# Attention and two MLPs on one core: weights loaded one block a step, P split ahead of keys and queries, tables from four operations, and transposes between the MLP's matmuls

**Profile.** How to read it: one execution, slowest core, us unless ns; L and a number is a source line. 1 busy time by engine, 2 the same in 40 slices (tenths; PEclk the granted TensorE clock), 3 DMA queues, 4 the chain that set the end, 5 groups by cost and what they waited for, 6 DMA issues and landing times.

```text
span 692.8 us, 9312 instructions
## 1 busy us (share of the span) xinstructions
PE 627.4 (91%) x2904; PEld 505.1 (73%) x2904; DVE 466.9 (67%) x983; ACT 364.0 (53%) x765; POOL 474.5 (68%) x604
## 2 busy tenths in 40 slices
PE   2887888888898888888999999999999999999996
PEld 1555677676676676666788888888888888888885
DVE  5672766666667666666422225988888888888884
ACT  3763444444454444444322226766677666776664
POOL 4677767777766766667776776767767767767652
PEclk9999999999999999999999999999999999999998
DMA  7986121212121212110132221000001000010001
GB/s 218 262 258 175 45 62 31 62 51 76 46 72 46 77 47 77 46 45 1 44 112 93 91 92 61 2 0 1 1 3 59 1 0 1 0 62 1 0 1 61
DMA packets 67798, 41.30 MB, mean 60 GB/s; under 512 B 13984, under 2 KB 62112, under 8 KB 67744
## 3 DMA queue, kind: packets, MB, share of 16 engines
q1 hardware_dynamic: 67744, 40.66, 20.3%
HBM read 37.49 MB, written 3.15 MB: 59 GB/s over the span
## 4 chain that ended last, share of the span: by engine, by line
PE 64%; DVE 19%; ACT 9%; issue 5%; POOL 2%; DMA 0%; DVEq 0%; ACTq 0%; SPq 0%; POOLq 0%
PE ps L599 30%; PE ps L630 26%; DVE k_lo L961 4%; ACT arena L730 4%; ACT kq_hi L749 3%; DVE kq_hi L964 3%; DVE pt_lo L977 3%; DVE ps L1008 3%; DVE arena L955 2%; PE ps L556 2%; POOL arena L418 1%; DVE stats L986 1%; PE ps L543 1%; PE ps L557 1%; PE ps L558 1%
## 5 line engine op out<-in xcount | busy, mean ns | idle before, releaser
L599 PE MATMUL ps<-xT_hi,wi_hi 128*128 128x512 f32 x384 | 153.6, 400 | 3.3 <-POOL wi_lo L399 2.6
L599 PE MATMUL ps<-xT_hi,wi_lo 128*128 128x512 f32 x384 | 150.7, 392 | 0.0
L599 PE MATMUL ps<-xT_lo,wi_hi 128*128 128x512 f32 x384 | 150.2, 391 | 0.0
L409 POOL TENSOR_TENSOR wo_lo<-w_raw,wo_hi 128x512 fp32r<-128x512 f32 x96 | 125.5, 1308 | 8.0
L399 POOL TENSOR_TENSOR wi_lo<-w_raw,wi_hi 128x512 fp32r<-128x512 f32 x96 | 124.1, 1293 | 7.9
L407 POOL TENSOR_SCALAR wo_hi<-w_raw 128x512 fp32r<-128x512 f32 x96 | 72.1, 751 | 46.2 <-PE ps L630 46.2
L418 POOL TENSOR_SCALAR arena<-arena,stats 128x256 f32<-128x256 f32 (+1 forms) x96 | 44.2, 466 | 82.1 <-DVE stats L988 81.8
L394 POOL TENSOR_SCALAR wi_hi<-w_raw 128x512 fp32r<-128x512 f32 x96 | 59.6, 620 | 52.8 <-PE ps L599 52.8
L1014 DVE TENSOR_TENSOR g_lo<-ps,g_hi 128x512 fp32r<-128x512 f32 x96 | 65.9, 687 | 33.0 <-ACT g_hi L813 32.6
L599 PEld LDWEIGHTS ps<-xT_hi,wi_hi 128*128 128x128 f32 x384 | 72.7, 189 | 17.3 <-POOL wi_lo L399 3.0
L813 ACT ACTIVATE g_hi<-ps 128x512 fp32r<-128x512 f32 x96 | 57.9, 603 | 52.0 <-DVE ps L1008 44.1
(11 more groups left out here) (85 smaller groups left out, 1200.5 us busy)
## 6 DMA issues: line engine op xcount, KB each, us to landing
w_raw<-in_moe_w_in_dram SPq DMA_DIRECT2D x32, 256.0 KB, 2.9
w_raw<-in_moe_w_out_dram SPq DMA_DIRECT2D x32, 256.0 KB, 3.1
arena<-in_k_dram SPq DMA_DIRECT2D x52, 112.0 KB, 2.5
arena<-in_q_dram SPq DMA_DIRECT2D x60, 64.0 KB, 2.3
arena<-in_v_dram SPq DMA_DIRECT2D x12, 256.0 KB, 3.6
out_dram<-arena SPq DMA_DIRECT2D x12, 256.0 KB, 2.3
arena<-in_v_dram SPq DMA_DIRECT2D x10, 192.0 KB, 2.9
arena<-in_k_dram SPq DMA_DIRECT2D x4, 448.0 KB, 5.2
```

Source lines behind the costliest of these rows:

```text
L409: pool.tensor_tensor(wo_lo[:, n % 2], src, wo_hi[:, n % 2].bitcast(F32), ALU.subtract).then_inc(wo_lo_done, 1)
L599: mm = pe.matmul(dst, ws[:, n % 2, w], xs[:, kd, tok], start=i == 0, stop=i == 3 * KD - 1)
```

**Starting point.**

| | before |
|---|---|
| median of 3 runs | 691.63 us (688.99 to 693.01) |
| profiled execution, its own time | 694.64 us |
| its span | 692.8 us |
| TensorE matmul busy | 627.4 us (91%) |
| VectorE, ScalarE, GpSimd busy | 466.9, 364.0, 474.5 us |
| TensorE busy in 0 to 80 us | 57.85 us |
| TensorE busy in each 40 us from 80 to 320 | 32.82 to 35.01 us (the stretch 160 to 204 is cut differently) |
| TensorE idle ahead of product_in, released by wi_lo | 2.6 us |
| DMA share in 20:40, 80:120, 120:160 | 0.92, 0.18, 0.23 |

**Task.**

```python
scores = scale * np.matmul(q, k.transpose(0, 1, 3, 2))
rel = pos[:, None] - pos[None, :]
is_global = pos[None, :] < int(n_global)
is_local = (rel >= 0) & (rel < int(n_local))
keep = is_global | is_local
dist = np.where(is_global & ~is_local, float(n_local), np.abs(rel).astype(np.float32))
bias = -slopes[:, None, None] * dist[None, :, :]
scores = np.where(keep, scores + bias[None], -1000000000.0)
a = np.exp(scores - np.max(scores, axis=-1, keepdims=True))
a = a / (np.sum(a, axis=-1, keepdims=True) + 1e-09)
x = np.matmul(a, v)                     # then (B*S, H*D)
h = x @ moe_w_in
x = np.maximum(0.01 * h, h) @ moe_w_out
h = x @ moe2_w_in
P = a0 + a1*h + a2*h**2 + a3*h**3
Q = 1.0 + abs(b0)*abs(h) + abs(b1)*h**2
out = (P / (Q + 1e-06)) @ moe2_w_out
```

**Patch.** Weight blocks: 5 are loaded early, then one block with each later pair's loads; the two halves of a block have semaphores of their own. GpSimd splits blocks 0 and 1 at the start. The distance tables come from four VectorE operations on one layout of 384 columns, with causality put in by GpSimd's affine_select; the flag is made on VectorE, and the scores of pairs 0 and 1 precede the branch. ScalarE and VectorE split P of pair j - 1 ahead of keys and queries of pair j. In a step TensorE does two matmuls of product_in (LEAD), the transposes, eight more, the values, and the last two; both heads' scores go to one PSUM bank. Left out below: the new semaphores, the branch for other counts, and unchanged lines.

```diff
@@ -38,8 +38,8 @@
     OVER = PAIRS - FIRST + 1
     W = 2 * P
     COUNTS_DONE = 4
-    FIRST_TILE_DONE = COUNTS_DONE + 8
-    OTHER_TILES_DONE = FIRST_TILE_DONE + 8
+    DISTANCES_DONE = COUNTS_DONE + 4
+    EARLY_WEIGHTS = 5
     assert H * D == DM and NGLOB + REACH == P and FIRST == NF
     SLOPES = [2.0 ** (-8.0 * (h + 1) / H) for h in range(H)]
     SCALE = float(D) ** -0.5
@@ -47,9 +47,9 @@
     def tile_of(i):
         return i // TPB, i % TPB
 
-    def s_bank(j):
-
-        return 2 * (j % 2) if j < AHEAD else 6
+    def s_slot(j, h):
+
+        return (2 * (j % 2) + h, 0) if j < AHEAD else (6, h * W)
 
     def p_bank(j):
 
@@ -129,8 +129,7 @@
         x_all = cut(12288, 2, P)
         kq_in = cut(3072 + 3 * KD * P, 2, 3 * W)
 
-        tmp = [w_raw[:, NF - 1 - i // 2, i % 2 * 512:(i % 2 + 1) * 512].rearrange("p (k w) -> p k w", k=2)
-               for i in range(6)]
+        tmp = [w_raw[:, NF - 1 - i // 2, i % 2 * 512:i % 2 * 512 + 3 * P] for i in range(6)]
 
         den = cut(1536, 3, 512)
         num = cut(3072, 3, 512)
@@ -274,53 +274,62 @@
                     sp.dma_start(v_in[p0:p0 + n, i % 2, half].rearrange("p (g c) -> p g c", g=KD),
                                  v[b_].rearrange("g s c -> s g c")[k0:k0 + n]).then_inc(v_in_s[i % 2], 16)
 
-            def load_weights(mlp, f):
-                w_in, w_out = ((w_in1, w_out1), (w_in2, w_out2))[mlp]
+            def load_weights_in(mlp, f):
+                w_in = (w_in1, w_in2)[mlp]
                 if mlp:
                     sp.wait_ge(wo_lo_done, STEPS - NF + f + 1)
                 sp.dma_start(w_raw[:, f, 0:512].rearrange("p (k c) -> p k c", k=KD),
                              w_in[:, f * P:(f + 1) * P].rearrange("(k p) c -> p k c", p=P)).then_inc(w_in_s[f], 16)
-                sp.dma_start(w_raw[:, f, 512:1024], w_out[f * P:(f + 1) * P, :]).then_inc(w_in_s[f], 16)
+
+            def load_weights_out(mlp, f):
+                w_out = (w_out1, w_out2)[mlp]
+                sp.dma_start(w_raw[:, f, 512:1024], w_out[f * P:(f + 1) * P, :]).then_inc(w_out_s[f], 16)
+
+            def load_weights(mlp, f):
+                load_weights_in(mlp, f)
+                load_weights_out(mlp, f)
 
...
 
             load_queries_and_keys(0)
             load_values(0)
+            load_weights_in(0, 0)
             load_queries_and_keys(1)
             load_values(1)
             sp.dma_start(rat_a, a.partition_broadcast(P)).then_inc(coef_in, 16)
             sp.dma_start(rat_b, b.partition_broadcast(P)).then_inc(coef_in, 16)
-            for f in range(3):
-                load_weights(0, f)
+            load_weights_in(0, 1)
             sp.wait_ge(flag_done, 1)
             fast = sp.value_load(flag[0:1, 0:1], min_val=0, max_val=1)
             with sp.If(fast > 0):
                 load_queries_and_keys(2)
-                for f in range(3, 5):
-                    load_weights(0, f)
+                load_weights_out(0, 0)
+                load_weights_out(0, 1)
                 load_values(2)
                 load_queries_and_keys(3)
-                for f in range(5, 8):
-                    load_weights(0, f)
+                load_weights(0, 2)
                 load_values(3)
                 load_queries_and_keys(4)
-                for f in range(8, 11):
-                    load_weights(0, f)
+                load_weights(0, 3)
                 load_values(4)
                 load_twice(AHEAD)
+                load_weights(0, 4)
                 sp.wait_ge(table_done, H)
-                for f in range(11, NF):
-                    load_weights(0, f)
                 load_values(TIL + 1)
                 for j in range(AHEAD + 1, PAIRS):
                     load_twice(j)
+                    f = j - AHEAD - 1 + EARLY_WEIGHTS
+                    if f < NF:
+                        load_weights(0, f)
                     if j % KD == 2 and j // KD + 1 < NT:
                         load_values(j // KD + 1)
...
@@ -357,19 +366,23 @@
             rel = tmp[0].bitcast(I32)
             key = tmp[1].bitcast(I32)
 
-            def line(dst, c0, c1, kind, base, step, per_row):
-                pool.iota(dst[:, kind, c0:c1], [[step, c1 - c0]], base=base,
+            def line(dst, c0, c1, base, step, per_row):
+                pool.iota(dst[:, c0:c1], [[step, c1 - c0]], base=base,
                           channel_multiplier=per_row).then_inc(iota_done, 1)
 
-
-            line(rel, 0, P, 0, FAR, 0, 0)
-            line(rel, P, W, 0, 0, -1, 1)
-            line(key, 0, P, 0, FAR, 0, 0)
-            line(key, P, W, 0, 0, 1, 0)
-            line(rel, 0, NGLOB, 1, FAR, 0, 0)
-            line(rel, NGLOB, W, 1, REACH, -1, 1)
-            line(key, 0, NGLOB, 1, 0, 1, 0)
-            line(key, NGLOB, W, 1, FAR, 0, 0)
+            def causal(c0, c1, base):
+                pool.affine_select(out=rel[:, c0:c1], in_=rel[:, c0:c1], compare_op=ALU.is_ge, fill=float(FAR), base=base,
+                                   pattern=[[-1, c1 - c0]], channel_multiplier=1).then_inc(iota_done, 1)
+
+            line(rel, 0, P, 0, -1, 1)
+            line(rel, P, P + NGLOB, FAR, 0, 0)
+            line(rel, P + NGLOB, 3 * P, REACH, -1, 1)
+            line(key, 0, P, 0, 1, 0)
+            line(key, P, P + NGLOB, 0, 1, 0)
+            line(key, P + NGLOB, 3 * P, FAR, 0, 0)
+            pool.wait_ge(iota_done, 6)
+            causal(0, P, 0)
+            causal(P + NGLOB, 3 * P, REACH)
 
             def split_v(j):
                 i, hp = divmod(j, KD)
@@ -401,6 +414,7 @@
 
             def split_w_out(n):
                 f = n % NF
+                pool.wait_ge(w_out_s[f], 16 * (n // STEPS + 1))
...
@@ -429,19 +443,13 @@
 
             def make_first_tables(hp):
                 for h in (2 * hp, 2 * hp + 1):
-                    pool.tensor_scalar(tables[0][:, h], tmp[5][:, 0, P:W], -SLOPES[h] / SCALE, 1.0,
+                    pool.tensor_scalar(tables[0][:, h], tmp[2][:, 0:P], -SLOPES[h] / SCALE, 1.0,
                                        ALU.mult, ALU.mult).then_inc(first_table_done, 1)
 
-            def flag_step(ins):
-
-                flag_chain[0] += 1
-                ins.then_inc(flag_steps, 1)
-                pool.wait_ge(flag_steps, flag_chain[0])
-
             def step(n, attend):
 
                 j = FIRST + n
-                if n + 1 < 2 * STEPS and not (attend and n == 0):
+                if 0 < n < 2 * STEPS - 1:
                     split_w_in(n + 1)
                 if 0 <= n - LAG + 1 < 2 * STEPS:
                     split_w_out(n - LAG + 1)
@@ -449,39 +457,35 @@
                     split_v(j)
                     scale_p(j)
 
-            flag_chain = [0]
-            pool.wait_ge(setup, COUNTS_DONE)
-            flag_step(pool.tensor_scalar(flag_test[:, 0:1], count[:, 0:1], float(NGLOB), None, ALU.is_le))
-            flag_step(pool.tensor_scalar(flag_test[:, 1:2], count[:, 1:2], 1.0, None, ALU.is_ge))
-            flag_step(pool.tensor_scalar(flag_test[:, 2:3], count[:, 1:2], float(REACH), None, ALU.is_le))
-            flag_step(pool.tensor_tensor(flag_test[:, 0:1], flag_test[:, 0:1], flag_test[:, 1:2], ALU.mult))
-            flag_step(pool.tensor_tensor(flag_test[:, 0:1], flag_test[:, 0:1], flag_test[:, 2:3], ALU.mult))
-            pool.tensor_copy(flag[:], flag_test[:, 0:1]).then_inc(flag_done, 1)
             pool.wait_ge(flag_done, 1)
             fast = pool.value_load(flag[0:1, 0:1], min_val=0, max_val=1)
             with pool.If(fast > 0):
-                pool.wait_ge(setup, FIRST_TILE_DONE)
+                pool.wait_ge(setup, DISTANCES_DONE)
                 for hp in range(KD):
                     make_first_tables(hp)
+                    if hp == 0:
+                        high_w_in(0)
+                low_w_in(0)
                 for s in range(AHEAD + 4):
                     if s < AHEAD:
                         scale_p(s)
+                    if s == 1:
+                        high_w_in(1)
+                    if s == 2:
+                        low_w_in(1)
                     if s >= 4:
                         split_early_x(s - 4)
-                    if s == 9:
-                        high_w_in(0)
-                    if s == 11:
-                        low_w_in(0)
-                split_w_in(1)
                 for n in range(OVER):
                     step(n, True)
...
@@ -499,21 +503,19 @@
                     pe.wait_ge(max_done, 2 * (j - 1))
                 for h in range(2):
                     r = slice(h * D, (h + 1) * D)
-                    pe.matmul(ps[:, s_bank(j) + h, c * P:W], q_in[r, i % 2, hp], k_in[r, i % 2, hp, c * P:],
+                    pe.matmul(ps[:, s_slot(j, h)[0], c * P:W], q_in[r, i % 2, hp], k_in[r, i % 2, hp, c * P:],
                               start=True, stop=True).then_inc(s_ready, 1)
 
             def scores(j):
 
                 c = half0(j)
                 pe.wait_ge(kq_lo_done, 2 * (j - AHEAD + 1))
+                if j == AHEAD:
```

(89 more changed lines are left out.)

**Outcome.** Change in run time: -3.8%.

The changed kernel takes 665.43 us (664.3 to 666.21) where the kernel before takes 692.17 us (688.99 to 693.01): the ratio is 0.9621, 95% interval 0.9585 to 0.9656. The forecast was 660 us, range 650 to 672.

The account below looks back on a forecast made before the run. The prediction took TensorE, the largest share of the chain that ended last, as the engine to free. From 691.6 us it took 26 us for the steps and 6 us for the start: about 660 us, range 650 to 672.

Parts of the forecast that it names:

- the steps: Steps with one attention pair beside one MLP block: net about 0.95 us saved in each of 27, 26 us.
- the start: Before the steps: flag, tables and unwaiting scores 4 us less, TensorE's 2.6 us weight-block wait gone, together about 6 us.
- the new wait: In the steps, TensorE ahead of the scores: about 0.4 us a step, as keys and queries come later.
- the chain to the scores: From the transposes' end: 3.26 us plus some 0.2 us of hand-overs, against some 3.1 us of TensorE work.
- The term for tables and flag: At the start: flag on VectorE, four operations and scores not waiting for the flag, estimated 4 us less.
- The term for the weight block: At the start: the 2.6 us in which TensorE waits for the second weight block's low part fall away.
- One weight block a step: Weight loads, one block a step: they have idle DMA time to run in and should cost nothing.
- The stretch after the last pair: The part of the kernel after the last attention pair: unchanged.
- The prediction's rival: In the steps: later keys and queued weights make the scores' wait as long as the old; about 700 us; slower 0.03.

**Why the prediction was right in direction and range, and where its terms were off.**

**The main cause.** The gain comes first from splitting P ahead of keys and queries. With that order alone put back the changed kernel took 680.53 us, which gives back 15.1 of the 26.7 us gained, and TensorE stood 36.7 us ahead of the values again. In the kernel before it stood there 37.2 us in 27 steps, because VectorE made P's low part only after 1.10 and 0.72 us of work on keys and queries. After the change no such wait is left. With only what the change does inside the steps, and loads, tables, flag and early splits as before, the kernel took 675.85 us, 16.7 us under the kernel before.

**The sum.** The prediction took off 26 us for the steps and 6 us for the start, 32 us in all; the medians differ by 26.7 us. In the profiled executions the steps became 19.9 us shorter, 6 us less than forecast, and the start 8.4 us, 2.4 us more. The two errors offset each other in part, and that is luck.

**The term that was off: the new wait.** The prediction put 0.4 us a step on a new wait ahead of the scores, so 26 us of net gain in the steps. The wait measured 0.66 us (19.2 us in 29) and the stretch of the steps became 19.9 us shorter. The mechanism was right and the size wrong, because the chain to the scores was summed with durations measured beside other neighbours. The subtraction on the queries was taken at 0.72 us and took 1.40 us; it was moved to where GpSimd subtracts w_out's low part (wo_lo, 1.60 us). The keys' subtraction went the other way, from 1.10 to 0.73 us: before, it began 0.55 us ahead of the end of GpSimd's subtraction for w_in's low part (wi_lo), and after the change 0.18 us ahead of the end of GpSimd's high part of w_out (wo_hi). The two together went from 1.82 to 2.13 us, and these 0.31 us are about what the wait came out too long, 0.26 us.

With GpSimd's subtraction cut to 64 of 512 columns the one on the queries took 0.43 us and the kernel 642.48 us. So of what TensorE still waited ahead of the scores nearly all comes from the contention and not from the later place in the order; without it the kernel is 22.9 us faster. The cut also gives GpSimd less to do, but what the transposes wait for GpSimd was 2.8 us with and without it, so that is not where the time came from.

The timelines put a number on the contention. In all 30 steps of the changed kernel the queries' subtraction began while a GpSimd operation ran and ended 0.27 to 0.29 us after that operation's recorded end; in the kernel before it was 0.26 to 0.28 us in 29 steps, and in the one step in which it began beside none it took 0.42 us.

The Trainium skill, "SBUF — State Buffer", section "Who interferes with whom", says that a VectorE instruction with two SBUF inputs contends with a GpSimd instruction that reads SBUF, and that whoever comes first blocks the other. The traces agree in the main: the keys' subtraction, which started before wo_lo, took 0.73 us (0.69 us at its shortest), while wo_lo, started 0.27 us after it, was stretched to 1.60 us (1.28 us at its shortest); then the queries' subtraction ended 0.29 us after wo_lo. Alone it needs 0.43 us, so the block ended about 0.14 us before wo_lo's recorded end, which a strict reading of the rule wouldn't give.

**Which row the waits were counted by.** The prediction took TensorE's idle time from its matmuls, 1.38 us a step. The weight loads show more: 48.8 us in 29 waits before, 30.3 us in 29 after, 3.0 us with GpSimd's subtraction cut short. The steps went from 253.7 to 233.8 to 209.7 us, differences of 19.9 us (18.2 us without a fall of the clock that is told below) and 24.1 us. The weight loads' waits fell by 18.5 and 27.3 us, those of the matmuls by 19.6 us (37.2 less 17.6) and 17.0 us (17.6 less 0.6). For the change itself either row would do; for the cut of GpSimd's subtraction the matmuls' row falls 7.1 us short and the weight loads' row is 3.2 us too high. The Trainium skill, "Perfetto Trace Analysis", section "Identifying the Most-Contended Engine", calls the busy share of matmuls a poor measure of how near TensorE is to its limit, as matmuls are pipelined, and names MFU (the work done as a share of the peak) and the busy share of the weight loads instead. The trace agrees: from the changed kernel to the one with the subtraction cut short the steps' matmuls, the same in number within one, were busy 214.2 and 207.2 us, and the weight loads 170.8 and 172.3 us.

**The start.** The prediction had 4 us from the flag, the tables and the early scores and 2 us from the second weight block's split. The early part became 8.4 us shorter. The term for tables and flag was too large: the first scaling of P began at 11.81 instead of 13.32 us (the 14.95 us it was argued from is the second pair's), and of the lead some 1.4 us was left at the ninth pair, which began at 29.32 instead of 30.76 us.

The term for the weight block was too small. With its split alone put back behind the early pairs the kernel took 671.53 us, 6.1 us more. TensorE waited 3.0 us, and its granted clock was 0.87, 0.50 and 0.78 of full in the three stretches of 2 us behind the wait, which costs 0.26 + 1.0 + 0.44 = 1.7 us. The prediction counted the wait and not what the clock does after it. In the kernel before, the same wait of 2.6 us had the clock at 0.73, 0.50 and 0.92 behind it, and the stop ahead of the first scores, 2.2 us, had it at 0.79, 0.50 and 0.86: 1.7 us each, and in the changed kernel the clock stays at 1.00 there. So of the 8.4 us, 3.4 us are clock, 2.3 us the shorter wait for the weight block (2.6 to 0.3 us), 1.4 us the lead of the early pairs and 0.7 us the shorter stop ahead of the first scores (2.2 to 1.5 us). The remaining 0.6 us is not placed.

The clock's share is not the same in every execution. On one chip the kernel before took 690.1 us in both executions with a mean granted clock of 1.000, 692.6 us at 0.995 and 695.1 to 695.4 us at 0.990; its profiled execution had 0.990. The changed kernel had 1.000 once, at 664.67 us. At the full clock the gain is thus some 25.4 us, estimated across two chips. The full clock is 2.4 GHz and half of it 1.2 GHz; the Trainium skill, "TensorE: Matmul & The Clock Gate", section "What's actually happening", has the same two levels and idle time as the reason, and the trace agrees: with the split put back there were 0.02 us of matmuls in the 2 us before the fall.

**What the prediction had right about the rest.** One weight block a step was forecast to cost nothing: with the weights in the old bursts the kernel took 666.17 us, within 0.7 us. The stretch after the last pair was forecast unchanged: 360.8 and 360.7 us. The prediction's rival was that the later keys and queries make a wait as long as the old one; it did not come, but its mechanism exists: the weight loads stand idle for 30.3 us ahead of the scores.

**What the transposes' place brought.** With the transposes first in the step and eight matmuls ahead of the values the kernel took 663.89 us, no more than the changed one, so their place carries no measurable part of the gain. With the order of the splits put back, the changed kernel's stretch of the steps was still 7.2 us shorter than before. About 1.7 us of that is a fall of the clock in the kernel before (0.58 over 190 to 194 us, (1 - 0.58) x 4), right behind a stop of 1.9 us. Another 3.4 us (with some 0.6 us of the same fall) lies at the scores. From the first of their four matmuls to the next matmul of the MLP it took 0.58 us in the kernel before and 0.47 us with the order put back, in the 25 steps with a window of 256 keys. With the order put back both heads' scores still go to one bank, and the second head's don't wait for the split of the previous pair's attention output, as they do in the kernel before. The change of bank was not run alone, so the cause of these 3.4 us, and where the rest lies, stay open.

**What to carry to other kernels.**

When an operation is moved in an engine's program, its duration is not carried along: ask what the neighbouring engine does at the new place, and take the shortest duration in the trace as the undisturbed one. A wait that vanishes from one operand is often replaced by one for the next in the same queue, so sum the whole chain to that next consumer. Where TensorE stops for some microseconds, count the granted clock after the stop with the stop, and read its waits by the weight loads' idle time as well as by the matmuls'.

**What the runs showed of the hardware.**

- A VectorE subtraction of 64 x 256 float32 took 0.43, 0.72 or 1.40 us, by what GpSimd did beside it: it ended 0.26 to 0.29 us after the GpSimd operation that ran when it began, in 59 steps of 60. GpSimd's own subtraction for w_out took from 1.28 to 1.60 us, and its operation for the high part of w_out 0.62 or 1.06 us.
- One stop of 3.0 us, where the changed kernel stops for 0.3 us, came with first values 5.5 us later: 2.7 us by the wait, 1.7 us by the lower granted clock behind it, and 1.1 us that these rows don't explain.
- The granted clock fell to 0.50 behind stops of TensorE of 1.9, 2.2, 2.6 and 3.0 us, for a loss of 1.7 us each, but not behind every stop of such length: with the order of the splits put back, stops of up to 2.0 us stood ahead of the values and the clock stayed at 1.00.
- Loading the weights in bursts, with the DMA engines' share at 1.08 for 20 us, delayed the first values of the steps by 0.8 us (70.7 against 69.9 us).
